# Layer 1 of a mixer with two feed-forward layers: integer rounding of the turns, no Abs, and a pair's chain in one step

### What does this kernel compute?

```python
# x (4, 4096, 192), weight (8, 7); both layers: w_in (192, 2048), w_out (2048, 192)
w = softmax(weight)                              # per head, over the 7 taps
x = sum_k w[head, k] * x_padded[:, s + k, :]     # "mixed"
h = x @ w_in;  g = h * cos(h);        x = g @ w_out      # layer 1
h = x @ w_in2; g = where(h > 0, h, exp(min(h, 0)) - 1)
out = g @ w_out2                                         # layer 2
```

### What does the change do?

The rounding writes an int32 (the turns plus a quarter, rounded on conversion), the remainder subtracts from it with the quarter, and Sin is taken of that without Abs. In step c the function and g are now those of pair c+3 (before: c+2). All g_hi of layer 1 are made on ScalarE, for pair c+2, between the rounding and the Sin of pair c+3. The accumulators are copied in the seventh step of a tile instead of the eighth. The late order of two pairs is gone, the taps are spread otherwise over the steps, and two start-up waits differ.

```diff
-ROUND = 1.5 * 2.0**23
+QUARTER = 0.25
...
-        s1 = Signals(sem, 1, hi_on_act=(6, 7))
+        s1 = Signals(sem, 1, hi_on_act=tuple(range(PAIRS)))
...
-        mix_steps = {3: 3, 4: 3, 5: 2, 6: 2, 7: 3, 8: 1}
+        mix_steps = {3: 2, 4: 3, 5: 2, 6: 3, 7: 2, 8: 2}
...  # TensorE, step
-                if is_late(c):
-                    second_product(pe, s1, layers[0], i, c)
                 if pair_exists(i, c + LEAD):
                     t = (c + LEAD) // PAIRS
                     first_product(pe, s1, layers[0], slot1, before1, i, c + LEAD, x_taken,
                                   tiles(i, t + 3, TAKES) if tile_exists(i, t + 2) else None)
-                if c >= 0 and pair_exists(i, c) and not is_late(c):
+                if c >= 0 and pair_exists(i, c):
                     second_product(pe, s1, layers[0], i, c)
...  # ScalarE
-                act.activation(phase[:, n, :], slots[n][:],
-                               ACT.Identity, bias=ROUND).then_inc(s1.inner, 1)
-
-            def fold(i, c):
+                act.activation(phase[:, n, :].bitcast(I32), slots[n][:],
+                               ACT.Identity, bias=QUARTER).then_inc(s1.inner, 1)
+
+            def cosine(i, c):
 
                 if not pair_exists(i, c):
                     return
                 n = slot1[c % PAIRS]
                 act.wait_ge(s1.reduced, pairs(i, c + 1))
-                act.activation(phase[:, n, :], phase[:, n, :], ACT.Abs).then_inc(s1.folded, 1)
-
-            def cosine(i, c):
...
-                act.wait_ge(s1.folded, pairs(i, c + 1))
-                act.activation(phase[:, n, :], phase[:, n, :], ACT.Sin,
-                               bias=math.pi / 2, scale=-TWO_PI).then_inc(s1.func, 1)
+                act.activation(phase[:, n, :], phase[:, n, :], ACT.Sin, scale=-TWO_PI).then_inc(s1.func, 1)
 
             def step(i, c):
...
-                if c >= 1 and k == PAIRS:
+                round_turns(i, c + LEAD)
+                g_hi_on_act(act, s1, i, c + 2)
+                if c >= 1 and k == PAIRS - 1:
                     take_output(act, i, t)
-                if not is_late(c):
-                    round_turns(i, c + LEAD)
-                fold(i, c + 2)
-                g_hi_on_act(act, s1, i, c + 1)
-                cosine(i, c + 2)
-                if is_late(c):
-                    round_turns(i, c + LEAD)
+                cosine(i, c + LEAD)
...  # VectorE
-                dve.scalar_tensor_tensor(phase[:, n, :], phase[:, n, :], ROUND, slots[n][:],
+                dve.scalar_tensor_tensor(phase[:, n, :], phase[:, n, :].bitcast(I32), QUARTER, slots[n][:],
                                          ALU.subtract, ALU.subtract).then_inc(s1.reduced, 1)
...
-                if c == 1 - LEAD:
-                    dve.wait_ge(w_lo, G_PIECES)
+                if c < 2 - LEAD:
+                    dve.wait_ge(w_lo, EARLY_PIECES + c + LEAD)
...
-                if not is_late(c):
-                    reduce_turns(i, c + LEAD)
-                activation(i, c + 2)
-                if is_late(c):
-                    reduce_turns(i, c + LEAD)
+                reduce_turns(i, c + LEAD)
+                activation(i, c + LEAD)
...
-                if pair_exists(i, c + 2):
-                    g_hi_on_dve(dve, s1, i, c + 2)
```

More of the change, by code:

```diff
@@ L24 @@
 F32R = mybir.dt.float32r
+I32 = mybir.dt.int32
 ALU = mybir.AluOpType
@@ L64, in __init__ @@
         self.reduced = sem(f"reduced{n}")
-        self.folded = sem(f"folded{n}")
         self.func = sem(f"func{n}")
@@ L190, in mixed_ffn_kernel @@
         STAGE_ONLY = 5
-        G_PIECES = 5
         stage_of = [0, 1, 2, 3, 4] + [STAGE_ONLY] * (2 * PIECES - STAGE_ONLY)
@@ L435, in mixed_ffn_kernel @@
         assert slot2[0] == (slot1[PAIRS - 1] + 1) % 3
-        mix_steps = {3: 3, 4: 3, 5: 2, 6: 2, 7: 3, 8: 1}
+        mix_steps = {3: 2, 4: 3, 5: 2, 6: 3, 7: 2, 8: 2}
         assert sum(mix_steps.values()) == MIX
         EARLY_MIX = -(-MIX // (LEAD + 1))
-        def is_late(c):
-            return c >= 1 and (c + LEAD) % PAIRS in (LEAD + 2, LEAD + 3)
         def turn_input(pe, i, t):
@@ L549, in fold @@
                 act.wait_ge(s1.reduced, pairs(i, c + 1))
-                act.activation(phase[:, n, :], phase[:, n, :], ACT.Abs).then_inc(s1.folded, 1)
-            def cosine(i, c):
-                if not pair_exists(i, c):
-                    return
-                n = slot1[c % PAIRS]
-                act.wait_ge(s1.folded, pairs(i, c + 1))
-                act.activation(phase[:, n, :], phase[:, n, :], ACT.Sin,
-                               bias=math.pi / 2, scale=-TWO_PI).then_inc(s1.func, 1)
+                act.activation(phase[:, n, :], phase[:, n, :], ACT.Sin, scale=-TWO_PI).then_inc(s1.func, 1)
             def step(i, c):
```

### Where does the old version spend its time?

The page is one execution under the profiler, slowest core; times in us unless marked ns, Lnnn a source line. Parts: engine busy times, 40 slices in busy tenths (PEclk is TensorE's granted clock), DMA queues, the critical chain, the costliest instruction groups (busy, mean ns, idle before and its releaser), DMA issues.

```text
span 2425.9 us, 31338 instructions
## 1 busy us (share of the span) xinstructions
PE 2385.2 (98%) x10624; PEld 1960.3 (81%) x10624; DVE 1587.9 (65%) x1872; ACT 1619.6 (67%) x1970; POOL 1347.9 (56%) x589
## 2 busy tenths in 40 slices
PE   4999999999999999999999999999999999999998
PEld 3888888888888888878788888888888888888887
DVE  7888888888888888888864444444444444444443
ACT  5887888788888878878765555555555555555554
POOL 2555555555555555656665555555555555555554
PEclk9999999999999999999999999999999999999999
DMA  3010000000000000111110110110110100101100
GB/s 87 16 31 31 15 30 24 22 30 15 30 30 15 30 24 30 40 33 33 61 35 27 33 39 26 32 39 26 32 39 26 32 28 30 39 26 32 39 14 13
DMA packets 84607, 75.07 MB, mean 31 GB/s; under 512 B 26193, under 2 KB 63057, under 8 KB 84561
## 3 DMA queue, kind: packets, MB, share of 16 engines
q1 hardware_dynamic: 84561, 74.48, 10.0%
HBM read 45.10 MB, written 29.36 MB: 31 GB/s over the span
## 4 chain that ended last, share of the span: by engine, by line
PE 90%; POOL 4%; issue 3%; DVE 2%; ACT 2%; DMA 0%; SPq 0%; DVEq 0%; POOLq 0%; ACTq 0%
PE acc_a L273 27%; PE acc_b L279 18%; PE slot L254 9%; PE slot L255 9%; PE slot L257 9%; PE slot L256 9%; PE slot L258 9%; POOL g_lo L388 3%; PE slot L456 1%; PE slot L837 1%; DVE mixed L606 1%; ACT phase L550 0%; DVE g L662 0%; ACT phase L541 0%; DMA g<-in_moe_w_out 0%
## 5 line engine op out<-in xcount | busy, mean ns | idle before, releaser
L388 POOL TENSOR_TENSOR g_lo<-g,g_hi 128x1024 fp32r<-128x1024 f32 x512 | 1249.9, 2441 | 1048.5 <-DVE g_hi L376 876.8
L902 DVE SCALAR_TENSOR_TENSOR g<-phase,slot 128x1024 f32<-128x1024 f32 x256 | 312.6, 1221 | 613.9 <-ACT phase L873 595.8
L871 ACT ACTIVATE phase<-slot 128x1024 f32<-128x1024 f32 x256 | 263.4, 1029 | 495.7 <-PE slot L258 495.7
L662 DVE TENSOR_TENSOR g<-phase,slot 128x1024 f32<-128x1024 f32 x256 | 311.6, 1217 | 165.9 <-ACT phase L558 165.9
L254 PE MATMUL slot<-xa_hi,in_a_hi 128*128 128x512 f32 x1024 | 403.2, 394 | 12.3 <-DVE g L662 4.9
L541 ACT ACTIVATE phase<-slot 128x1024 f32<-128x1024 f32 x256 | 263.4, 1029 | 225.5 <-PE slot L258 224.6
L255 PE MATMUL slot<-xa_lo,in_a_hi 128*128 128x512 f32 x1024 | 399.6, 390 | 0.0
L256 PE MATMUL slot<-xa_hi,in_a_lo 128*128 128x512 f32 x1024 | 399.5, 390 | 0.0
L257 PE MATMUL slot<-xb,in_b_hi 128*128 128x512 f32 x1024 | 399.5, 390 | 0.0
L258 PE MATMUL slot<-xb,in_b_lo 128*128 128x512 f32 x1024 | 399.1, 390 | 0.0
L651 DVE SCALAR_TENSOR_TENSOR phase<-phase,slot 128x1024 f32<-128x1024 f32 x256 | 310.2, 1212 | 24.5 <-ACT phase L541 24.5
(11 more groups left out here) (81 smaller groups left out, 2427.3 us busy)
## 6 DMA issues: line engine op xcount, KB each, us to landing
x_raw<-mid SPq DMA_DIRECT2D x64, 256.0 KB, 2.8
out<-out_t SPq DMA_DIRECT2D x32, 384.0 KB, 2.6
x_raw<-in_x SPq DMA_DIRECT2D x32, 256.0 KB, 2.8
mid<-y_a SPq DMA_DIRECT2D x32, 256.0 KB, 2.1
mid<-y_b SPq DMA_DIRECT2D x32, 256.0 KB, 2.2
x_t<-mid SPq DMA_DIRECT2D x64, 128.0 KB, 3.2
x_raw<-in_x SPq DMA_DIRECT2D x64, 64.0 KB, 2.5
stage<-in_moe_w_out SPq DMA_DIRECT2D x4, 512.0 KB, 4.2
```

What stands on the lines that cost most here:

```text
L388: pool.tensor_tensor(g_lo[:, c % G_BUFS, :], g[:, c % 2, :], g_hi[:, c % G_BUFS, :].bitcast(F32), ALU.subtract).then_inc(s.g_lo_ready, 1)
L662: dve.tensor_tensor(g[:, c % 2, :], phase[:, n, :], slots[n][:], ALU.mult).then_inc(s1.g_ready, 1)
L902: dve.scalar_tensor_tensor(g[:, (c + LEAD) % 2, :], phase[:, n, :], 1.0, slots[n][:], ALU.subtract, ALU.max).then_inc(s2.g_ready, 1)
```

### How fast was the old version?

| | |
|---|---|
| profiled execution, device time | 2427.7 us (span 2425.9 us) |
| TensorE busy | 2385.2 us (98%) |
| VectorE busy | 1587.9 us (65%) |
| ScalarE busy | 1619.6 us (67%) |
| GpSimd busy | 1347.9 us (56%) |
| 200 to 1200 us (layer 1): TensorE, VectorE, ScalarE, GpSimd busy | 997.25, 842.28, 806.29, 563.64 us |
| 1420 to 2300 us (layer 2): TensorE, VectorE, ScalarE, GpSimd busy | 880.00, 411.56, 476.55, 499.35 us |
| longest waits of TensorE for VectorE's g in all (L254) | 4.9 us |

### What happened to the run time?

The kernel now needs 1.2% more time.

The changed kernel takes 2457.16 us (median of 4 runs, 2456.9 to 2457.54) against 2428.32 us before in the same comparison: 28.8 us more, a ratio of 1.0118 with a 95% interval of 1.01 to 1.0135.

A forecast was written before the change was run, and what follows sets the result against it. TensorE bounds layer 1 at 37.3 us per tile; the new VectorE-ScalarE chain with taps, split and waits sums to 39.3 us. About 30 tiles times 2 us, less overcounting, give 55 us more: 2482 us, range 2440 to 2508 us.

The forecast's parts named there:

- the sum: Whole kernel: about 30 tiles with taps times 2 us, less possible overcounting in hand-overs and taps, gives 55 us more.
- the chain sets the pace: Layer 1: remainder, Sin and product of one pair in each step, then taps, make a tile slower than TensorE's 37.3 us.
- the ordinary tile: Token tile of eight pairs in layer 1: 28.2 + 8.3 + 0.9 + 1.6 + 0.3 = 39.3 us, against 37.3 us.
- eight chains: Remainder, Sin and product, 3.49 us per pair; with overlap and two hand-overs 3.5 us, or 28.2 us per tile.
- the fourteen taps: VectorE's taps after the chains: an estimated 8.3 us per tile, with three taps taking 1.91 us.
- the first step: ScalarE's split (1.81 us) stands between Sin and the next rounding, so VectorE waits about 1.6 us more per tile.
- the two subtractions: VectorE's split of the second part, counted as 0.9 us per tile.
- the input copies: Copies in the second step of a tile, adding about 0.3 us per tile.
- wait for the accumulator copies: Lag holds up these copies, behind the rounding of the seventh step; TensorE waits for them at the next tile.
- The other side: Chain fits under TensorE's tile, a few tenths of a microsecond shorter per pair; TensorE wins 0.3 us per tile: 2418 us.
- the missing Abs: Removing Abs is less work, on ScalarE, which was taken to have room; no size given.

### Why was the prediction right in direction and range, and where its sum was wrong?

The prediction was 2482 us, with a range of 2440 to 2508 us, and slower as the likely side; measured were 2457.16 us against 2428.32 us, 28.8 us more where the sum had 55. That the range held was in part luck: the largest part of the measured loss is a collision that the sum did not have. With the collision taken out the kernel took 2436.48 us, less than the range's lower end of 2440 us.

**The cause, as the runs show it.** The change puts the remainder on VectorE, Sin on ScalarE and the product with h on VectorE, all of one pair, one behind the other in one step, and the taps behind them. VectorE stands still for 1.13 us during each Sin, so a pair costs 3.48 us and a tile 37.68 us, over the 36.9 to 37.0 us that TensorE needs. With no slack left, what holds VectorE up is paid almost in full. The largest such thing, and the main cause of the measured loss, is a collision with GpSimd: in six tiles near the end of layer 1 two 64x256 subtractions of VectorE take 2.57 and 2.52 us instead of 0.42 us each while GpSimd makes the lo part of a piece of layer 2's weights and then that of g. These 4.25 us more make the tile 3.90 us longer (41.58 against 37.68 us). With that piece moved one step earlier on GpSimd, and nothing else changed, the kernel took 2436.48 us: 20.7 of the 28.8 us were this. The remaining 8.1 us are a later start (5.8 us at the second tile) and ordinary tiles of 37.68 instead of 37.32 us (9.0 us in 25 of them), less what the last tiles, which have no taps, and the long tiles of the kernel before (38.08 us) give back.

**Right: the chain sets the pace.** The prediction said that VectorE and ScalarE, waiting for each other, would be slower than TensorE. After the change ScalarE is idle 0.2 us in 300 us before its rounding, which needs only h: h is always ready. With six of the taps done on half of the columns only, about 1.6 us per tile less for VectorE, ordinary tiles fell from 37.68 to 36.92 us and the kernel to 2428.32 us, with TensorE busy all the time in ordinary tiles.

**Wrong size: the ordinary tile.** The sum gave 39.3 us for a tile; it is 37.68 us, or 37.7 us by its parts: 28.0 for eight chains (forecast 28.2), 7.0 for the fourteen taps (forecast 8.3), 1.4 for the first step, where the split on ScalarE delays the next rounding (forecast 1.6), and 1.3 for the second, with the two subtractions and the input copies (forecast 0.9 + 0.3). The term that failed is the taps. They were estimated from one group of three that took 1.91 us (14/3 of it would be 8.9 us; how 8.3 came of it the prediction does not say), and groups of three take 1.45 and 1.72 us after the change. The row was read rightly, but it holds a wait: in the tile before that starts at 801.86 us, eleven of the fourteen taps stand in groups that start while GpSimd's g_lo is in hand, and the fourteen take 8.1 us. After the change every group starts with GpSimd free, and they take 7.0 us. So 2 us per tile became 0.36 us. In a sum that is compared with 37.3 us, an error of 1.6 us in 39.3 us takes away four fifths of the difference.

**Missed: the collision.** The sum took the 0.9 us of the two subtractions as fixed. In ordinary tiles they take 0.42 us each because GpSimd's g_lo ends before they start (821.24 against 821.39 us in the changed kernel), and its weight piece was placed right behind that g_lo. The clue was in the trace before, VectorE and then GpSimd:

```profile
999.92 2.47 DVE L603 TENSOR_SCALAR mixed<-x_t,taps 128x512 f32<-128x512 f32 x2
...
999.44 2.40 POOL L715 TENSOR_TENSOR in_a_lo<-stage,in_a_hi 128x1024 fp32r<-128x1024 f32 x1
```

There a pair of tap operations took 2.47 us in such a tile, next to the same piece of GpSimd's, and 0.75 us in other tiles. Before, VectorE had the slack to take most of it (38.08 against 37.32 us per tile). The Trainium skill, page "SBUF — State Buffer", section "Who interferes with whom", states that a VectorE instruction with two SBUF inputs contends with a GpSimd instruction that reads SBUF, that who comes first holds the shared port to the end, and that a VectorE instruction with at most one SBUF input stays clear of it outside the two-port modes. This case agrees on all three: the subtractions (both inputs in SBUF) end 0.27 to 0.28 us after GpSimd's instructions; two taps moved into the time of Sin took 3.29 instead of 1.14 us beside g_lo, where the first, which came before g_lo, went through and the second waited; and the product and the remainder, which read h from PSUM, keep 1.21 to 1.22 us beside a g_lo. The pair of taps of 2.47 us has only one tensor input in SBUF and was held up all the same; whether it ran in a two-port mode no run here shows.

**Missed: the start.** TensorE waited 12.9 us instead of 4.7 us for the last early piece of layer 1's weights. VectorE starts its lo part at 49.30 us instead of 43.86 us, and TensorE goes on 5.45 us later (50.76 against 45.31 us). The lo part now comes behind three whole chains with their standing still (3.4 us in all, against 0.4 us of waiting for Sin before). About 2 us more are again a collision: two taps take 3.27 us beside a g_lo (33.75 to 36.16 us) where a pair took 1.14 us before. After TensorE's wait the granted clock is 0.50 in both kernels (the 1.2 GHz level; 45 to 50 us before, 50 to 55 us after), and the first ten matmuls take 4.43 us in both, so the clock is no part of these 5.45 us.

**Wrong place: where the lag arrives.** The prediction had TensorE wait for the accumulator copies in each tile. After the change that wait came only in the long tiles (five times, up to 2.9 us). In ordinary tiles the lag reached TensorE at the copies of the turned input (26 waits, up to 0.3 us). The place did not matter to the sum: the pace is that of the chain.

**The other side, and what it hid.** The prediction's way to a faster kernel was 2418 us, if the chain fitted under TensorE's tile. The rounding without Abs, put alone into the kernel before, took 2416.82 us. That the two numbers are so near is chance: that kernel has no chain in one step, and the late pairs stay. Beside it the kernel before took 2429.73 us, so the change holds a gain of 12.9 us and a loss of about 40.3 us. The prediction counted the missing Abs only as less work for an engine with slack. It probably also shortens the way to g_lo, for which TensorE's weight loads waited 0.33 us in a tile before and for nothing that is listed with the rounding alone; that this is all of the gain is not shown.

### What carries over to other kernels?

When a change puts instructions of two engines that need each other into one step, add up that loop from start to start, with the standing still, and compare it with the tile time of the bounding engine; busy shares of 59% and 64% did not show it here. When the margin is about 1%, take every term from the whole tile and not from one group, and look for tiles that differ from the rest: five of 32 held more than half of the loss. A duration read from a trace can hold a wait for another engine, as the 1.91 us of three taps did, and changes when the work is moved. Before moving work of VectorE in time, check which of its instructions take all their tensor inputs from SBUF and what GpSimd has in hand at that moment; filling a gap of 1.13 us with such instructions cost 156 us more (2613.43 against 2457.16 us).

### What did the runs show of the hardware?

- A narrow VectorE subtraction (64x256, both inputs in SBUF) that meets a GpSimd instruction of 2.4 us takes 2.5 to 2.6 us instead of 0.42 us. Two of them in a row can lose to two GpSimd instructions in a row: the second GpSimd instruction begins (1011.93 us) before the first VectorE one has ended (1012.25 us).
- Two taps of VectorE (scalar_tensor_tensor, both tensor inputs in SBUF) that start within a g_lo of GpSimd take 1.31 to 1.40 us in the kernel before, against 1.14 us with GpSimd free in the kernel after.
- The int32 forms cost nothing: ScalarE's rounding of 128x1024 to int32 takes 1029 ns in the kernel with the rounding alone, as the float form did before, and 1010 ns in the changed kernel; VectorE's remainder takes the int32 input at 1216 against 1212 ns. The 19 ns between the two int32 kernels are not explained.
- From the end of Sin to the start of VectorE's product 0.02 to 0.12 us pass, so eight chains could be added up to within 0.2 us of the measured 28.0 us.
